# Key and value rows in five whole tiles of 128 rows, opening loads merged and on two queues

## What was changed

Keys and values are laid out on the host as 640 rows, partition by partition, so that a pair is one transfer of 128 contiguous rows (2,560 bytes of keys, 2,580 of values) and the last tile is whole. The 64 spare key rows repeat the first ones; the spare value rows are zeros, their ones column too, so they add nothing. The ones come with the load; the fills of GpSimd go, except for one. Subtraction and exponential become one operation per pair. In the opening, queries and the first two value tiles are issued by ScalarE (query tiles 1 and 2 in one transfer, 3 to 5 in another), the rest by SyncE; every later load stays on SyncE.

```diff
-FILLS = PAIRS + 1
+FILLS = 1
-            for b, p in ((1, 0), (1, 1), (0, 2), (0, 3)):
-                pool.memset(v_tile(b, p)[:, :, P:], 1.0).then_inc(filled, 1)
             pool.memset(kv[:, :], 0.0).then_inc(filled, 1)
...
-            def load_rows(dst, src, b, p, in_sem):
-                full = (ST - 1) * P
-                sp.dma_start(dst[:, 0:ST - 1, 0:P], src[b, p, 0:full, :].rearrange("(t s) e -> s t e", s=P))\
-                  .then_inc(in_sem, 16)
-                sp.dma_start(dst[0:TAIL, ST - 1, 0:P], src[b, p, full:SEQ, :]).then_inc(in_sem, 16)
...
-                load_rows(k_tile(b, p), k, b, p, loaded_kv(b, p, k_in, k_in_spare)[0])
+                sp.dma_start(k_tile(b, p), k[b, p]).then_inc(loaded_kv(b, p, k_in, k_in_spare)[0], 16)
...
-                load_rows(v_tile(b, p), v, b, p, loaded_kv(b, p, v_in, v_in_spare)[0])
+                sp.dma_start(v_tile(b, p), v[b, p]).then_inc(loaded_kv(b, p, v_in, v_in_spare)[0], 16)
...
-            load_q(0, 0)
             load_kt(0, 0)
-            load_q(0, 1)
             load_k(0, 0)
             load_kt(0, 1)
-            load_q(0, 2)
             load_k(0, 1)
-            load_v(0, 0)
             load_kt(0, 2)
-            load_q(0, 3)
-            load_v(0, 1)
             load_k(0, 2)
+            load_v(0, 2)
             load_kt(0, 3)
             load_k(0, 3)
-            load_q(0, 4)
-            load_v(0, 2)
-            load_q(0, 5)
             load_v(0, 3)
...
-                    for t, (tiles, rows) in enumerate(PARTS):
-                        act.wait_ge(k_sub_ready, 2 * (PAIRS * b + m) + t + 1)
-                        act.activation(k_tile(b, m)[0:rows, tiles, :], k_tile(b, m)[0:rows, tiles, :], ACT.Exp)\
-                           .then_inc(k_exp_ready, 1)
+                    act.wait_ge(k_sub_ready, PAIRS * b + m + 1)
+                    act.activation(k_tile(b, m), k_tile(b, m), ACT.Exp).then_inc(k_exp_ready, 1)
...
+            def load_opening():
+
+                rows = q[0:SEQ, :].rearrange("(t r) d -> r t d", r=QT)
+                act.dma_start(q_tile(0, 0), q[0:QT, :]).then_inc(q_in[0], 16)
+                act.dma_start(q_sb[:, 1:QRING, :], rows[:, 1:QRING, :]).then_inc(q_in[1], 16)
+                act.dma_start(v_tile(0, 0), v[0, 0]).then_inc(v_in[0], 16)
+                act.dma_start(v_tile(0, 1), v[0, 1]).then_inc(v_in[1], 16)
+                act.dma_start(y_sb[0:QT, 4:4 + QRING, :], rows[:, QRING:, :]).then_inc(q_in_late, 16)
+
+            load_opening()
             for step, n in SCALAR_0:
...
-                    for tiles, rows in PARTS:
-                        part = k_tile(b, m)[0:rows, tiles, :]
-                        maxima = src[0:rows, 0:P].unsqueeze(1).to_broadcast([rows, tiles.stop - tiles.start, P])
-                        dve.tensor_tensor(part, part, maxima, ALU.subtract).then_inc(k_sub_ready, 1)
+                    dve.wait_ge(*loaded_kv(b, m, k_in, k_in_spare))
+                    maxima = src[:, 0:P].unsqueeze(1).to_broadcast([P, ST, P])
+                    dve.tensor_tensor(k_tile(b, m), k_tile(b, m), maxima, ALU.subtract).then_inc(k_sub_ready, 1)
...
                     for t in range(ST):
-                        rows = P if t < ST - 1 else TAIL
-                        mm = pe.matmul(dst[:, 0:VCOLS], k_tile(b, m)[0:rows, t, :], v_tile(b, m)[0:rows, t, :],
+                        mm = pe.matmul(dst[:, 0:VCOLS], k_tile(b, m)[:, t, :], v_tile(b, m)[:, t, :],
                                        start=(t == 0), stop=(t == ST - 1))
...
+    def key_tiles(a):
+
+        a = by_pair(a)
+        return in_tiles(np.concatenate([a, a[:, :, :spare]], axis=2))
+
+    def value_tiles(a):
+
+        a = np.pad(by_pair(a), ((0, 0), (0, 0), (0, 0), (0, VCOLS - P)), constant_values=1.0)
+        return in_tiles(np.pad(a, ((0, 0), (0, 0), (0, spare), (0, 0))))
```

More of the change, by code:

```diff
@@ L26 @@
 ST = -(-SEQ // P)
-TAIL = SEQ - (ST - 1) * P
 QT = 96
@@ L86 @@
 KEEP_WARM = [10, 10, 0, 0, 6, 4, 2, 6, 0, 3, 0, 3, 1, 1, 0, 4, 1, 0, 0, 0, 1, 0]
-PARTS = ((slice(0, ST - 1), P), (slice(ST - 1, ST), TAIL))
 SEVEN = (1, 5, 2, 6, 3, 7, 4)
@@ L504, in program @@
         v_in_spare = [sem(f"v_in_spare{n}") for n in range(2)]
-        q_in_spare = [sem(f"q_in_spare{n}") for n in range(QRING)]
+        q_in_late = sem("q_in_late")
         k_max_ready, k_sub_ready, k_exp_ready, k_eps_ready, k_rec_ready = (
@@ L524, in heads, with loaded_q @@
             return ap.rearrange("p (h d) -> p h d", h=HEADS)
-        def loaded(b, n, ring, spare_sems):
-            size = len(ring)
+        def loaded_q(b, t):
             if b == 0:
-                return (ring[n], 16) if n < size else (spare_sems[n - size], 16)
-            return ring[n % size], 16 * (2 * b + n // size)
+                return (q_in_late, 16) if t >= QRING else (q_in[min(t, 1)], 16)
+            return q_in[t % QRING], 16 * (2 * b + t // QRING - (t % QRING == 2))
         def loaded_kv(b, p, ring, spare_sems):
@@ L737, in _ @@
                     split_unit(n)
[L738 to L741, removed]
             for n, e in enumerate(order):
@@ L779, in load_q @@
                 sp.dma_start(q_tile(b, t), q[b * SEQ + t * QT:b * SEQ + (t + 1) * QT, :])\
-                  .then_inc(loaded(b, t, q_in, q_in_spare)[0], 16)
+                  .then_inc(loaded_q(b, t)[0], 16)
             def store_x(b, half):
@@ L1301, in max_q @@
             def max_q(b, t):
-                dve.wait_ge(*loaded(b, t, q_in, q_in_spare))
+                dve.wait_ge(*loaded_q(b, t))
                 dve.tensor_reduce(q_max[:, t, :], heads(q_tile(b, t)), AX_X, ALU.max).then_inc(q_max_ready, 1)
@@ L1317, in item_out @@
                 if kind == "KM":
-                    in_sem, value = loaded_kv(b, m, k_in, k_in_spare)
-                    dve.wait_ge(in_sem, 2 * value)
-                    for tiles, rows in PARTS:
-                        part = k_tile(b, m)[0:rows, tiles, :]
-                        maxima = src[0:rows, 0:P].unsqueeze(1).to_broadcast([rows, tiles.stop - tiles.start, P])
-                        dve.tensor_tensor(part, part, maxima, ALU.subtract).then_inc(k_sub_ready, 1)
+                    dve.wait_ge(*loaded_kv(b, m, k_in, k_in_spare))
+                    maxima = src[:, 0:P].unsqueeze(1).to_broadcast([P, ST, P])
+                    dve.tensor_tensor(k_tile(b, m), k_tile(b, m), maxima, ALU.subtract).then_inc(k_sub_ready, 1)
                 elif kind == "KV":
@@ L1587, in item @@
                     if last == "KM":
-                        pe.wait_ge(k_sub_ready, 2 * (PAIRS * of + number + 1))
+                        pe.wait_ge(k_sub_ready, PAIRS * of + number + 1)
                     elif last == "KV":
@@ L1598, in item @@
                 elif kind == "KV":
[L1599 to L1603, removed]
+                    pe.wait_ge(k_exp_ready, PAIRS * b + m + 1)
+                    pe.wait_ge(*loaded_kv(b, m, v_in, v_in_spare))
                     for t in range(ST):
-                        rows = P if t < ST - 1 else TAIL
-                        mm = pe.matmul(dst[:, 0:VCOLS], k_tile(b, m)[0:rows, t, :], v_tile(b, m)[0:rows, t, :],
+                        mm = pe.matmul(dst[:, 0:VCOLS], k_tile(b, m)[:, t, :], v_tile(b, m)[:, t, :],
                                        start=(t == 0), stop=(t == ST - 1))
@@ L1704, in second_product @@
                 mm.then_inc(y_done, 1)
-            first_kv = item_no(0, "KV", 0)
             pe.wait_ge(ident_set, 2)
@@ L1710, in _ @@
                     pe.matmul(acc_banks[0][:, 0:P], ident[:, :], ident[:, :], start=True, stop=True)
-                if n == first_kv:
-                    pe.wait_ge(filled, FILLS)
                 if FIRST_ITEMS[n] == ("QT", 5):
@@ L1753, in quarters, with in_tiles, by_pair @@
         return np.stack(parts, axis=1).reshape(-1, P, 4, 2 * P)
+    spare = ST * P - SEQ
+    def in_tiles(a):
+        return a.reshape(BATCH, PAIRS, ST, P, -1).transpose(0, 1, 3, 2, 4)
+    def by_pair(a):
+        return a.reshape(BATCH, PAIRS, 2, SEQ, HD).transpose(0, 1, 3, 2, 4).reshape(BATCH, PAIRS, SEQ, P)
+    def key_tiles(a):
[4 more added lines that the diff above has]
+        return in_tiles(np.pad(a, ((0, 0), (0, 0), (0, spare), (0, 0))))
     def rows(w):
@@ L1760 @@
         "q": q.transpose(0, 2, 1, 3).reshape(TOKENS, D),
-        "k": k.reshape(BATCH, PAIRS, 2, SEQ, HD).transpose(0, 1, 3, 2, 4).reshape(BATCH, PAIRS, SEQ, P),
+        "k": key_tiles(k),
         "k_t": k.reshape(BATCH, PAIRS, 2, SEQ, HD).transpose(0, 1, 2, 4, 3).reshape(BATCH, PAIRS, P, SEQ),
-        "v": v.reshape(BATCH, PAIRS, 2, SEQ, HD).transpose(0, 1, 3, 2, 4).reshape(BATCH, PAIRS, SEQ, P),
+        "v": value_tiles(v),
         "w_g1": quarters([inputs["moe_w_gate"], inputs["moe_w_val"]]),
```

## The computation

```python
q_s = exp(q - max(q, axis=-1));  q_s = q_s / (sum(q_s, axis=-1) + 1e-9)
k_s = exp(k - max(k, axis=2));   k_s = k_s / (sum(k_s, axis=2) + 1e-9)   # over the sequence
kv  = einsum('bhsd,bhse->bhde', k_s, v)
x   = einsum('bhsd,bhde->bhse', q_s, kv)          # to (4608, 512)
g = x @ w_gate
x = (g * sigmoid(g) * (x @ w_val)) @ w_out        # hidden 1536
h = maximum(maximum(x @ w1, x @ w2), x @ w3)      # hidden 768
out = h @ w2_out
```

## Where the time went without the edit

| what | before |
|---|---|
| time, median of 3 | 1513.75 us |
| span of the profiled execution | 1512.2 us |
| TensorE busy (0 to 1512 us) | 1479.5 us, 98% |
| VectorE, ScalarE, GpSimd busy | 54%, 36%, 43% |
| moved by DMA, 10 to 20 us | 276 GB/s, busy share 1.15 |
| moved by DMA, 50 to 60 us | 348 GB/s, busy share 1.07 |
| TensorE busy, 0 to 70 us | 54.55 us |
| TensorE busy, 70 to 190 us | 112.2 us |

### One profiled run, no edit

The page is one execution under the profiler, slowest core; times in us unless marked ns, Lnnn a source line. Parts: engine busy times, 40 slices in busy tenths (PEclk is TensorE's granted clock), DMA queues, the critical chain, the costliest instruction groups (busy, mean ns, idle before and its releaser), DMA issues.

```text
span 1512.2 us, 20750 instructions
## 1 busy us (share of the span) xinstructions
PE 1479.5 (98%) x7002; PEld 1229.6 (81%) x7002; DVE 810.3 (54%) x1340; ACT 542.8 (36%) x996; POOL 655.8 (43%) x525
## 2 busy tenths in 40 slices
PE   7799999999999999999999999999999999999999
PEld 7677778888788888888888888888888888888898
DVE  5656476855867647655464444534633533543444
ACT  5545354534434324432342222444322322322322
POOL 5667565657523335321251152878813313312211
PEclk9899999999999999999999999999999999999999
DMA  9997586876767665745656564395775485475595
GB/s 251 297 352 253 191 271 225 278 244 223 266 209 232 205 232 169 236 145 156 228 178 199 179 195 156 119 360 219 267 260 174 138 282 185 148 232 180 173 326 189
DMA packets 180375, 333.51 MB, mean 221 GB/s; under 512 B 13872, under 2 KB 68144, under 8 KB 172592
## 3 DMA queue, kind: packets, MB, share of 16 engines
q1 hardware_dynamic: 175088, 322.75, 64.8%
q10 hardware_dynamic: 5184, 9.44, 1.9%
HBM read 256.90 MB, written 75.24 MB: 220 GB/s over the span
## 4 chain that ended last, share of the span: by engine, by line
PE 88%; DVE 4%; ACT 3%; issue 3%; DMA 1%; POOL 1%; SPq 1%; ACTq 0%; DVEq 0%
PE round L1673 13%; PE round L1675 13%; PE round L1676 13%; PE y_bank L1701 9%; PE y_bank L1702 8%; PE y_bank L1703 8%; PE third_bank L1673 5%; PE third_bank L1675 5%; PE third_bank L1676 5%; PE att_bank L1606 2%; PE round L1559 1%; PE round L1561 1%; PE round L1560 1%; ACT xops L1215 1%; PE att_bank L1611 1%
## 5 line engine op out<-in xcount | busy, mean ns | idle before, releaser
L663 POOL TENSOR_TENSOR h<-hid,h 128x512 fp32r<-128x512 f32 (+1 forms) x156 | 201.1, 1290 | 515.4 <-ACT h L1172 515.2
L1673 PE MATMUL round<-xops,wring 128*128 128x512 f32 (+1 forms) x930 | 356.6, 383 | 3.3 <-DVE c L1397 2.8
L1676 PE MATMUL round<-xops,wring 128*128 128x512 f32 (+1 forms) x930 | 352.7, 379 | 0.0
L1675 PE MATMUL round<-xops,wring 128*128 128x512 f32 (+1 forms) x930 | 352.7, 379 | 0.0
L1462 DVE TENSOR_TENSOR y_sb<-y_sb,y_bank 128x512 f32<-128x512 f32 x232 | 158.5, 685 | 229.8 <-PE y_bank L1703 229.4
L1673 PEld LDWEIGHTS round<-xops,wring 128*128 128x128 f32 x930 | 174.8, 188 | 39.0 <-DVE c L1397 3.2
L1676 PEld LDWEIGHTS round<-xops,wring 128*128 128x128 f32 x930 | 174.8, 188 | 33.4
L1675 PEld LDWEIGHTS round<-xops,wring 128*128 128x128 f32 x930 | 175.0, 188 | 31.5
L1172 ACT ACTIVATE h<-hid 128x512 fp32r<-128x512 f32 (+1 forms) x156 | 95.4, 612 | 203.9 <-DVE hid L1423 125.6
L1701 PE MATMUL y_bank<-h,wout 128*128 128x512 f32 x384 | 151.7, 395 | 0.0
L1703 PE MATMUL y_bank<-h,wout 128*128 128x512 f32 x384 | 149.7, 390 | 0.0
(11 more groups left out here) (202 smaller groups left out, 2570.9 us busy)
## 6 DMA issues: line engine op xcount, KB each, us to landing
wring<-kept SPq DMA_DIRECT2D x216, 512.0 KB, 4.1
wout<-kept_o SPq DMA_DIRECT2D x36, 1024.0 KB, 6.8
wring<-kept SPq DMA_DIRECT2D x108, 256.0 KB, 3.3
stage<-x_dram SPq DMA_DIRECT2D x32, 512.0 KB, 5.9
kept<-wring SPq DMA_DIRECT2D x9, 1792.0 KB, 9.5
kept<-wring SPq DMA_DIRECT2D x12, 1024.0 KB, 6.2
raw<-w_g SPq DMA_DIRECT2D x21, 512.0 KB, 5.6
x_dram<-y_sb SPq DMA_DIRECT2D x36, 256.0 KB, 4.2
```

The costliest lines, as they stand in the source:

```text
L663: pool.tensor_tensor(h[:, t, 1, 0:cols], hid[:, t, 0:cols], h[:, t, 0, 0:cols].bitcast(F32), ALU.subtract).then_inc(h_lo_ready, 1)
L1673: pe.matmul(dst[:, 0:g.cols], hi, x1, start=(i in (1, 5) and c == 0), stop=False, skip_group_check=True)
L1675: pe.matmul(dst[:, 0:g.cols], hi, x2, start=False, stop=False, skip_group_check=True)
L1676: mm = pe.matmul(dst[:, 0:g.cols], lo, x1, start=False, stop=(c == 1), skip_group_check=True)
```

## On the chip

The kernel now needs 0.83% less time.

The kernel after the change takes 1501.98 us (median of 4 runs, 1500.6 to 1502.46), against 1513.72 us before: ratio 0.9917, 95% interval 0.9905 to 0.993. That is 11.7 us less. The profiled execution took 1500.6 us, its span is 1498.4 us.

The account below looks back on a forecast made before the run. From 190 us on TensorE was taken to bound the kernel, so gains come from the opening: 1.5 + 1.4 + 1.0 = 3.9 us, 1513.75 - 3.9 = 1509.9 us, with a range of 1503.5 to 1514.5.

Parts of the forecast that it names:

- doesn't change its work there: TensorE from 190 us on: wider value tiles leave the key-value product's work unchanged, so batches 3 to 7 bring almost nothing.
- two waits for loads: Opening: TensorE's 1.07 us for first value rows and VectorE's 0.88 us for pair 2's keys both go, bringing 1.5 us.
- three waits of TensorE between 25 and 35 us: Waits on the query chain through GpSimd and ScalarE, together 4.08 us: a third goes, 1.4 us.
- the wait where batch 1 starts: The 3.71 us before 49.40 and half clock at 50 to 60 us: shorter waits bring 1 us.
- The feared loss: New pause at 40 to 70 us, low clock another 10 us: 4.4 us lost against some 2 won, 1516.2 us.

## Afterwards

### Why the prediction was wrong

**The main cause.** Before, the product of keys and values of a pair had four tiles of 128 rows and one of 64. TensorE paid for the change to 64 rows and back in each of the 32 products: where nothing waits, 1.62 us from the matmul before a product to the one behind it, against 1.26 us with five whole tiles, 0.36 us each. With only the 64-row tile put back into the new kernel it took 1511.68 us, 9.7 us of the 11.7 us lost again. With the whole tile and nearly all the rest undone it took 1504.04 us, 9.0 us less than the kernel before beside it.

**The step that failed: "doesn't change its work there".** The prediction took the product of keys and values as unchanged on TensorE, since it has ten matmul records for its five tiles and five tiles afterwards too, and so gave the 20 products of batches 3 to 7 almost nothing. TensorE hardly waits there (busy 204.67 of 210 us), so nearly every 0.36 us of its own is on the path: up to 20 x 0.36 = 7.2 us. In the traces the lead grew by 6.4 us from the thirteenth product to the last, and not at all (4.19 and 4.17 us) with the 64-row tile put back. The count of matmuls was the same; the height of the last tile, 64 rows before and 128 after, wasn't looked at. The trace of the kernel before already had the sign: in its lines by form the two 64-row records of a product averaged 323 ns, the eight 128-row ones 274 ns, and the next matmul started 1.40 us after the product's start, where the five whole tiles of the new kernel need 1.03 us.

**It is the change of height, not the short matmul.** With all five tiles at 64 rows, which leaves out half the rows of four of them, a product took 1.62 us from neighbour to neighbour, like one with a single short tile, and the kernel 1510.84 us. Were each 64-row matmul slow, five would have cost five times as much. Matmul by matmul, in the product with one short tile: whole tiles start 0.11 us apart, the first 64-row matmul 0.20 us behind the last of them, the second 0.21 us behind the first, and the next 128-row matmul 0.20 us behind that, against 0.03 us behind the last whole tile in the new kernel. The excess, 0.09 + 0.10 + 0.17, is the 0.36 us; from the second on, the short matmuls of the kernel with 64 rows throughout start 0.11 us apart too. The Trainium skill, "TensorEngine Tiling (Array Packing)", Key Properties, says that a change of tiling mode drains TensorE. The trace fits that, with 0.36 us for a change of height and the change back, but it doesn't show that taking 64 rows is such a change of mode; the page gives no time for it. The Trainium skill, "TensorE: Matmul & The Clock Gate", section "Why this matters for your kernels", has a matmul with a short contraction of 32 take as long as one of 128. The trace fits that at 64 rows: the records of the kernel with 64 rows throughout have a median of 272 ns, those of whole tiles 275 ns.

**The opening: right place, wrong terms.** Forecast were 1.5 us from two waits for loads (TensorE's for the first value rows, VectorE's for the keys of pair 2), 1.4 us from three waits of TensorE between 25 and 35 us, behind the chain that prepares the queries, and 1.0 us from the wait where batch 1 starts. Both waits for loads went, but the work behind them started only some 0.25 us earlier, since other loads now land later. VectorE could start on the second query tile at 7.54 us, against 5.98 us, and TensorE waited 1.30 us, against 0.38 us, for the maximum of keys behind it; the transposed keys of pair 2 came at 12.54 us, against 11.99 us. That the first query tile was late too (5.11 against 3.29 us) isn't what held the product: with the opening loads on one queue it came at 3.38 us, and the product started at 10.84 us, against 10.81 us. The three waits in the query chain sum to 4.52 us, against 4.08 us, so that term didn't come. The wait of batch 1 near 48 us fell from 3.71 to 2.73 us, about as forecast; in the kernels with the 64-row tile, two operations or one queue put back it was 2.31, 2.45 and 3.19 us, so the close match is partly luck. The stretch from 50 to 60 us ran at a granted clock of 0.75 in place of 0.56. Taken together, what isn't the 64-row tile brings 1513.74 - 1511.68 = 2.1 us by the medians (its ratio's interval, 0.9977 to 1.0, makes that 0 to 3.5 us) and 4.2 us by the lead in the two profiled executions, against the 3.9 us forecast. Two of the three terms, 2.9 us of it, came to little or nothing.

**What of the rest brings those 2 us is open.** One queue in place of two took 1501.37 us, two subtractions and exponentials in place of one took 1502.0 us, both the time of the new kernel. The transfers of long rows, the merged query loads and the fills that went are left. Short rows in two transfers were put back only together with one queue and two operations: 1504.04 us, 2.7 us more than with one queue alone, and a wait of 2.61 us for values in the opening that the kernel with one queue, in the same order of loads, doesn't have. That points to the transfers, but the intervals overlap, and neither they nor the fills were isolated.

**The other side.** The feared loss, a new pause between 40 and 70 us that keeps the clock low for another 10 us, didn't come: the granted clock was 0.75 from 50 to 60 us and 1.00 from 60 to 70 us.

### What to carry to other kernels

Where TensorE is the bottleneck, look at the heights of matmuls as well as at their number and columns: a short last tile among full ones costs two changes, here 0.36 us, and padding it with zeros cost TensorE nothing here (275 ns for a 128-row matmul, 272 ns for a 64-row one, both started 0.11 us apart). In the lines by form, a short form whose mean is longer than the full one's is the sign, and the time from the matmul before a group to the one after it is the price. Put a gain on an engine that hardly waits ahead of gains in an opening, where one wait that goes can leave the next one in charge: here two went, and the work behind them came 0.25 us earlier.

### What the runs showed of the hardware

At a granted clock of 1.00, the change of matmul height cost 0.36 us for two changes, whether one tile of the five or all five had 64 rows. Only a part of it shows as busy time: in the kernel before, the product's ten records lasted 1.47 us, 0.20 us longer than the 1.27 us of whole tiles; the rest lies in the start of what follows (1.40 against 1.03 us from the product's start to the next matmul's).
